# A new order of products and result tiles in the second MoE of a fused attention and MoE kernel

## What was changed

On TensorE, in blocks 1 to 7, the order is now p1, p5, p2, p3, tiles 0 to 4, p6, tiles 5 to 7, p7, tiles 8 to 10, p4, tile 11. Before it was p1, p5, two tiles, p2, p3, three tiles, p6, three tiles, p7, two tiles, p4, two tiles. On ScalarE the rounding of block 0's c12 stands behind the copy of block 1's p1 and ahead of the copy of p5. On VectorE block 0's u2 stands ahead of the low parts of block 1's plain quarters of `w_in`.

```diff
--- before.py
+++ after.py
@@ -1257,11 +1257,12 @@
                 round_sums(b, 1)
                 round_g(b, 0, "c11")
                 sides(b, 0, "c12")
-                round_g(b, 0, "c12")
                 for j in range(1, BLOCKS):
                     if j > 1:
                         sides(b, j - 1, "c22")
                     keep(b, j, "p1")
+                    if j == 1:
+                        round_g(b, j - 1, "c12")
                     keep(b, j, "p5")
                     if j == 1:
                         sides(b, j - 1, "c22")
@@ -1693,8 +1694,8 @@
                 sums_low(b, 0)
                 x2_lower(b, 1)
 
+                upper_sum(b, 0)
                 quarters_low(b, 1)
-                upper_sum(b, 0)
                 sums_low(b, 1)
                 leaky(b, 0, "c11")
                 result_12(b, 0)
@@ -2077,16 +2078,15 @@
                 for j in range(1, BLOCKS):
                     quarter_product(b, j, "p1")
                     quarter_product(b, j, "p5")
-                    out_tiles(b, j - 1, 0, 2)
                     quarter_product(b, j, "p2")
                     quarter_product(b, j, "p3")
-                    out_tiles(b, j - 1, 2, 3)
+                    out_tiles(b, j - 1, 0, 5)
                     quarter_product(b, j, "p6")
                     out_tiles(b, j - 1, 5, 3)
                     quarter_product(b, j, "p7")
-                    out_tiles(b, j - 1, 8, 2)
+                    out_tiles(b, j - 1, 8, 3)
                     quarter_product(b, j, "p4")
-                    out_tiles(b, j - 1, 10, 2)
+                    out_tiles(b, j - 1, 11, 1)
                 out_tiles(b, BLOCKS - 1, 0, 2 * NT)
```

## The program it belongs to

```python
# first MoE: d_model 512, d_ff 1536
g = x @ w_gate
x = (g * (1.0 / (1.0 + np.exp(-g)))) * (x @ w_val) @ w_out
# second MoE: d_model 512, d_ff 2048
h = x @ w_in
g = np.maximum(h, 0.0) + alpha * np.minimum(h, 0.0)
out = (g @ w_out).astype(np.float32)
```

## The kernel as it stood

| what | value |
|---|---|
| median of three runs | 808.41 us (808.2 to 809.22) |
| the profiled execution's own time | 808.76 us |
| its span in the trace | 805.7 us |
| mean granted clock of TensorE | 0.996 |
| TensorE busy (matmul) | 786.5 us, 98% |
| VectorE busy | 582.1 us, 72% |
| ScalarE busy | 510.4 us, 63% |
| GpSimd busy | 376.1 us, 47% |
| result tiles, hi·hi (L1866, 512 columns) | 192 matmuls, mean 396 ns |
| products of 384 columns, hi·hi (L1866) | 192 in the group, mean 339 ns |

### Profiler output for the unedited kernel

How to read it: one execution, slowest core, us unless ns; L and a number is a source line. 1 busy time by engine, 2 the same in 40 slices (tenths; PEclk the granted TensorE clock), 3 DMA queues, 4 the chain that set the end, 5 groups by cost and what they waited for, 6 DMA issues and landing times.

```text
span 805.7 us, 12787 instructions
## 1 busy us (share of the span) xinstructions
PE 786.5 (98%) x4460; PEld 735.6 (91%) x4460; DVE 582.1 (72%) x1002; ACT 510.4 (63%) x1017; POOL 376.1 (47%) x330
## 2 busy tenths in 40 slices
PE   6999999999998999999999999999999999999998
PEld 5899999999977999999988888899999999888886
DVE  6999999999998888831387566559787028767564
ACT  4888888888887567652375565446676235665563
POOL 3342442442407866764543434186775545342411
PEclk8999999999999999999999999999999999999999
DMA  7854654653501022322313112231212232113102
GB/s 195 194 123 108 143 120 108 142 120 89 122 5 53 1 80 55 97 60 59 100 51 105 53 53 71 61 131 52 79 54 66 79 92 79 53 52 104 54 27 78
DMA packets 98750, 67.87 MB, mean 84 GB/s; under 512 B 31640, under 2 KB 86936, under 8 KB 98688
## 3 DMA queue, kind: packets, MB, share of 16 engines
q1 hardware_dynamic: 97056, 66.67, 31.1%
q10 hardware_dynamic: 1568, 0.39, 0.2%
q0 software_dynamic: 64, 0.00, 0.0%
HBM read 45.10 MB, written 3.15 MB: 60 GB/s over the span
## 4 chain that ended last, share of the span: by engine, by line
PE 83%; ACT 6%; DVE 6%; POOL 2%; issue 2%; DMA 0%; DVEq 0%; POOLq 0%; ACTq 0%
PE psum L1866 20%; PE psum L1868 20%; PE psum L1867 20%; PE psum L1762 9%; PE psum L1844 6%; PE psum L1823 3%; PE psum L1820 3%; ACT prob L939 3%; ACT pt_hi L913 2%; DVE xs L1378 1%; DVE ut_lo L1502 1%; POOL xs L760 1%; POOL w_lo L832 1%; DVE negmax L1312 1%; DVE pt_lo L1305 0%
## 5 line engine op out<-in xcount | busy, mean ns | idle before, releaser
L1305 DVE TENSOR_TENSOR pt_lo<-psum,pt_hi 128x384 fp32r<-128x384 f32 x192 | 97.4, 547 | 10.9 <-ACT pt_hi L913 9.8
L913 ACT ACTIVATE pt_hi<-psum 128x384 fp32r<-128x384 f32 x192 | 83.9, 488 | 33.7 <-PE psum L1762 30.6
L939 ACT ACTIVATE prob<-psum,rbias 128x768 f32<-128x768 f32 x96 | 95.8, 998 | 6.3 <-DVE rbias L1320 6.3
L1312 DVE TENSOR_REDUCE negmax<-psum 128x1 f32<-128x768 f32 x96 | 90.9, 947 | 0.3 <-PE psum L1823 0.2
L1762 PE MATMUL psum<-ident,prob 128*128 128x128 f32 x576 | 83.4, 282 | 7.7 <-ACT prob L939 7.5
L1762 PEld LDWEIGHTS psum<-ident,prob 128*128 128x128 f32 x576 | 64.5, 142 | 21.7 <-ACT prob L939 17.7
L843 POOL TENSOR_TENSOR w_lo<-w_out_raw,w_hi 128x512 fp32r<-128x512 f32 x32 | 45.3, 1436 | 72.8 <-ACT w_hi L1150 72.8
L1866 PE MATMUL psum<-w_hi,g_hi 128*128 128x512 f32 x192 | 76.1, 396 | 0.0
L1868 PE MATMUL psum<-w_hi,g_lo 128*128 128x512 f32 x192 | 75.8, 395 | 0.0
L1867 PE MATMUL psum<-w_lo,g_hi 128*128 128x512 f32 x192 | 75.7, 394 | 0.0
L832 POOL TENSOR_TENSOR w_lo<-w_raw,w_hi 128x1024 fp32r<-128x1024 f32 x18 | 43.4, 2417 | 60.2 <-ACT w_hi L964 60.2
(11 more groups left out here) (221 smaller groups left out, 2359.7 us busy)
## 6 DMA issues: line engine op xcount, KB each, us to landing
w_out_raw<-moe_w_out SPq DMA_DIRECT2D x32, 256.0 KB, 3.0
w_raw<-moe_w_in SPq DMA_DIRECT2D x32, 256.0 KB, 3.7
w_raw<-moe_w_gate SPq DMA_DIRECT2D x24, 256.0 KB, 3.3
w_raw<-moe_w_val SPq DMA_DIRECT2D x24, 256.0 KB, 3.3
w_raw<-moe_w_out SPq DMA_DIRECT2D x32, 192.0 KB, 2.7
ka<-tk_hi SPq DMA_DIRECT2D x30, 192.0 KB
raw_k<-k SPq DMA_DIRECT2D x16, 192.0 KB, 3.1
raw_v<-v SPq DMA_DIRECT2D x8, 384.0 KB, 3.3
```

The costliest lines, as they stand in the source:

```text
L913: nc.scalar.activation(pt_hi[:, at // GROUP % 2, 3 * hf:3 * hf + 3, t_cols(t)], u.rearrange("p (k n) -> p k n", k=3), ACT.Copy).then_inc(h ...
L939: nc.scalar.activation(prob[:, g % 2, :].rearrange("p (h n) -> p h n", h=2), psum[:, s0:s0 + 2, 0:HALF], ACT.Exp, bias=rbias[:, u, 0:1], s ...
L1305: nc.vector.tensor_tensor(pt_lo[part], u.rearrange("p (k n) -> p k n", k=3), pt_hi[part].bitcast(fp32), ALU.subtract).then_inc(lo_ok, 1)
L1312: nc.vector.tensor_reduce(negmax[:, u, 0:1], psum[:, s0:s0 + 2, 0:HALF], AX.XY, ALU.max, negate=True).then_inc(max_ok, 1)
```

## On the chip

New time over old: 1.0041, so close to no change.

The changed kernel takes 811.6 us (median of 8 runs, 810.76 to 813.76), against 808.57 us for the kernel before in the same comparison (8 runs, 807.62 to 810.58). The ratio is 1.0041, with a 95% interval of 1.0032 to 1.005: slower by 0.41%, about 3.3 us (the medians themselves lie 3.0 us apart). The profiled execution took 812.52 us with a span of 810.4 us, 4.7 us longer than the span before.

What follows compares the result with a forecast made beforehand. The prediction took TensorE to bound the second MoE; VectorE's later chain would cost +0.7 us a batch, +1.4 for two, of which it took 1.1, giving 809.5 us, range 807.5 to 811.0.

Steps and rivals of the forecast that it cites:

- What bounds the kernel, and where: Second MoE: TensorE binds, matmuls about 0.175 us apart for 384 columns, 0.235 for 512; only short stalls entering block 1 move.
- u2 ahead of the splits pushes VectorE's chain back: Block 0 into block 1: u2 waits for p6, so the splits, c12 and everything after come about 0.43 us later.
- The copies of p1 and p5 in block 1: Block 1: c12's rounding at about 415.7, then 0.43 and 0.49 us for p5's copy; p3 near 416.75, not 416.0.
- The later blocks: Later blocks: p2 follows p5 at once; p1's copy lands some 0.15 us before p2 would start, so nothing counted.
- The sum: Second MoE: third product and two tiles end at 419.2, against 418.5: +0.7 us a batch, +1.4 for two, 1.1 taken.
- The discount: Second MoE, two batches together: 1.1 us taken of the +1.4, as batch 2 may be milder.

## Looking back

### Why the prediction failed

In what follows p1 to p7 are the seven products of a block on TensorE, u2, u3, c12 and c22 sums that VectorE makes of them, and the copies of p1 and p5 are ScalarE's, out of PSUM.

The forecast was 809.5 us with a range from 807.5 to 811.0 us, "within 0.2%" as the likeliest outcome. The kernel took 811.6 us, slower by 0.41% (1.0032 to 1.005). The direction of the sum was right, its size (1.1 us) was less than half of the measured one (3.3 us by the ratio).

**What bounds the kernel, and where.** It said that TensorE bounds the second MoE, its matmuls following one another at a regular spacing, and that only short waits where block 0 passes into block 1 can move. That held. Each batch's second MoE grew by 2.44 us in the profiled execution, and 2.37 us of it arose before block 1's p6.

**u2 ahead of the splits pushes VectorE's chain back.** It said that u2 would wait for p6, so that the splits (the low parts of block 1's quarters of `w_in`), c12 and all behind them come 0.43 us later, and that block 1's p5 would then wait for c12. That held. Measured: u2 at 409.66 us, the splits at 410.14 instead of 409.35, and a loss of 0.86 us ahead of p5 where there had been none, for 0.43 us saved ahead of p7. In time from the start of block 0's p1, p5 moved from 9.12 to 9.49 us: 0.37 us later, against 0.3 forecast; c12's sum moved from 8.37 to 8.80 us, 0.43 us later. With the splits ahead of u2 again the wait of p5 went and p7's came back.

**The copies of p1 and p5 in block 1: here it failed.** It took the copies as held back only by ScalarE's own order, with c12's rounding ahead: with the rounding moved behind the copy of p1 it named no wait of p2 any more, and it let p3 start at 416.75 us, one rounding and one copy behind c12. It put the wait for VectorE's sums at nothing. But in block 1 and later each copy overwrites the copy of the block before, so it must wait for VectorE's last read of it: p1's for u3, p5's for c22. This stands in `keep`, and the prediction passed over it. In the kernel before, the two result tiles between p5 and p2, and c12's rounding ahead of the copy, hid it. There u3 and c22 on VectorE and the two copies on ScalarE (one row) read:

```profile
414.15 0.55 DVE L1605 TENSOR_TENSOR expg<-psum,expg 128x384 f32<-128x384 f32 x1
...
415.63 0.63 DVE L1605 TENSOR_TENSOR c<-expg 128x384 f32<-128x384 f32 x1
```

```profile
415.70 1.08 ACT L1159 ACTIVATE expg<-psum 128x384 f32<-128x384 f32 x2
```

u3 ends at 414.70 us, and p1's copy starts only at 415.70, right behind c12's rounding. Without the tiles p2 asks for the copy 1.4 us earlier. In the changed kernel the copy stood idle for u3 and started at 415.02 us, and p2 started at 415.65 us, after a loss of 1.08 us. The copy of p5 ended at 417.05 us, behind c22; p3 started at 417.50, behind p2's slow matmuls, but at full clock too it would have had to wait for that copy.

**The main cause of the slowdown** is this: in block 1 the four products in a row take away the two tiles that covered VectorE's sums u3 and c22 and the two copies that wait for them, while u2 ahead of the splits makes the same chain about 0.4 us later (c22 starts 11.97 us behind the start of block 0's p1, against 11.57). With the two tiles back in block 1 alone the time fell from 811.6 to 809.33 us, a ratio of 1.0014 to the kernel before. With the splits ahead of u2 again and the rest of the change kept it was 810.54 us, a ratio of 1.0022: p2 still lost 1.11 us, so the missing tiles cost on their own. With the four products still in a row, but block 1's copies in a place of their own and c12 rounded behind them, it fell to 808.79 us, a ratio of 1.0002 (0.9990 to 1.0013) to the kernel before. The place of their own without the later rounding gave 809.96 us, so the reuse of the place and the order on ScalarE both count. The later rounding was not run alone; in the changed kernel the copy of p5 waits for c22, 0.49 us beyond the rounding. Moving only u3 ahead did nothing for the time (811.21 us): p2's loss fell from 1.08 to 0.20 us, and p3's was 1.30 us, for c22.

**The clock was not in the sum.** In the profiled execution TensorE lost 0.86 and 1.08 us close together, and then its granted clock was 0.51 for 3.4 us, the 1.2 GHz level, in both batches. Some eleven matmuls in each started 0.32 us apart instead of 0.175 us. Part of this would have been waiting for the copy of p5 in any case; against the kernel with u3 ahead, whose p3 is bound by the same c22 at full clock, the net cost was 1.04 us in a batch. The Trainium skill describes a clock gate with two states, half and full rate ("TensorE: Matmul & The Clock Gate", What's actually happening), and the trace agrees: 0.32 us is 384 columns at 1.2 GHz. The half clock is not the main cause of the median. The kernel with u3 ahead kept the full clock and still took 811.21 us, and one of the eight timed executions of the changed kernel has a mean granted clock of 1.000 and took 811.05 us. The profiled one, at 812.52 us, lies above the median.

**The later blocks.** It said that p2 right behind p5 costs nothing there, as p1's copy lands 0.15 us ahead. That held: no first matmul of a product or tile behind block 1's p6 comes more than 0.06 us late in the changed kernel, and with the tiles back in block 1 alone and in all blocks the times were 809.33 and 809.35 us. From block 1's p6 to the end of the second MoE's matmuls the changed kernel took 110.87 us and the kernel before 110.80 us.

**The sum.** The forecast had +0.7 us in a batch and took 1.1 us for two. Measured at full clock (the run with u3 ahead, bound like the changed kernel) it is +1.33 us in a batch before block 1's p6, 2.7 us for two. With block 1's copies in a place of their own, where only ScalarE's order holds them back as the forecast had assumed, p6 came 0.74 us later than before: the forecast's 0.7. So the term that was missing is the wait for u3 and c22, 0.6 us in a batch at full clock. The discount, "as batch 2 may be milder", had no row behind it, and the two batches came out alike (2.44 us each). The range ended at 811.0 us, 0.6 us below the median.

### What to carry to other kernels

Before filler work between two dependent products is moved, list everything that the consumer's release hangs on, also the waits that protect a reused place: a copy out of PSUM can be late because its target is still being read, and a trace in which some other work hides that wait does not show it. The wait is then in the code alone, and its time is that of the last reader on the other engine. When a step is moved up on an engine that is full, take it only if its own input is already there: u2 moved ahead of work that was ready, and the engine stood idle for it while a whole chain slid. And where two waits of nearly a microsecond fall close together on TensorE, allow for a stretch at half clock behind them, as in both batches here.

### What the runs showed of the hardware

TensorE's granted clock fell to 0.51 and 0.52 for 3.4 to 3.5 us after two losses of 0.86 and 1.08 us within some 3 us (TensorE busy 2.36 us of 4.0). Neither was long by itself. With losses of 0.44, 1.11 and 0.41 us, and of 0.89, 0.20 and 1.30 us, in nearly the same stretch, the granted clock stayed at 1.00. What decides between these is not settled by the runs, and neither is how many of the executions of the changed kernel have the stretch at half clock.
